# A gated delta recurrence with two MLPs: two steps per stage, coupling products a pair ahead, the first MLP six f-tiles ahead of group 1, the gate's square on ScalarE

## The chip, the core and the metric

The kernel runs on one core of a Trainium2 chip. The core has TensorE (PE, matrix products, with its weight loads shown apart as PEld), VectorE (DVE), ScalarE (ACT), GpSimd (POOL) and SyncE (SP, which here only issues DMAs). Each engine works through its own queue in order; semaphores hold an instruction until another engine's has finished. The metric is the time of one execution on the device in microseconds, median of several runs.

## What is computed

The first part is a delta-rule recurrence over 768 tokens for 4 batches of 8 heads, head size 48. Its output, read as 3072 tokens of 384 features, goes through two MLPs with 2048 hidden features.

```python
for t in range(S):                       # S = 768, per batch and head
    y[t]  = q[t] @ state                 # state is 48 x 48
    v_old = state.T @ k_n[t]             # k_n: k divided by its norm
    state = state + beta[t] * outer(k_n[t], v[t] - v_old)
h = x @ w_in1                            # (3072, 384) @ (384, 2048)
g = where(h >= 1, h, where(h <= -1, 0, (h + 1)**2 / 4))
x = g @ w_out1
h = x @ w_in2
out = (h * clip(h + 3, 0, 6) / 6) @ w_out2
```

## The kernel before

**Recurrence.** The sequence is cut into chunks of 64 tokens (`C`). A step `t` is one chunk of one batch with its 8 heads, so there are `NT` = 48 steps. Two chunks of all four batches make a group of `SL` = 8 steps, and there are `NG` = 6 groups. Inside a chunk the recurrence becomes a triangular system; each 64x64 unit is split into two 32x32 diagonal blocks and an off-diagonal one. For a whole group at once VectorE inverts the diagonal blocks of all heads (`inv_step`, lines 624 to 651: four transposes into `Nb`, one scaling, 31 pairs of a product and an addition, one scaling of `Tb`; then four transposes in `invert_out`, line 681, to `TH` and `XH`). The gram matrices k k^T that it needs come from `gram` (line 266) and are copied from PSUM to `KK` by ScalarE (`gram_out`, line 483). The norms of k come from `squares` on POOL and `norm` on VectorE with a square root on ScalarE.

**One step on TensorE.** `state_product` (line 293) gives k S and q S into bank `P`, `masked` (283) gives q k^T into bank `Q`, `cross_a` and `cross_b` (303, 313) are the two coupling products for the off-diagonal block, `update_product` (322) gives U, `output_and_state` (335) gives the output and the state's increment, `transpose_y` (351) brings the output into the layout of the MLP's input. `P` belongs to the state product and output, `R` to couplings, update and state increment, `Q` in turn to masked products, grams and transposes, which `take_q` (261) arranges by a wait. ScalarE copies most results from PSUM; VectorE subtracts (`state_product`, 717), adds to the state (`state`, 726), applies the mask (`masked`, 712) and makes the low half of the transposed output (`transposed`, 735).

**MLP 1.** It runs a group behind: in group g the tile of group g-1 (512 tokens) is worked. A tile has `NF` = 16 f-tiles; an f-tile is 9 matmuls in `hidden` (361) into one of two banks and 9 in `project` (377) into three `ybank`s. Every factor is a sum of a high and a low half in fp32r, which makes three products of each. The gate's values go from the hidden bank to `ua` and `ub` on ScalarE (537), then on VectorE to `gp`, `gf`, and to the halves `ghi` and `glo` (743). Weights are split once by ScalarE and POOL (`split_w`), stored to `wsplit` and loaded from there for later tiles.

**Order.** All queues are written out by hand. Each of a group's 8 steps has two f-tiles between its parts on TensorE: hidden, coupling a, the first two thirds of a projection, coupling b, its last third, transpose and update, hidden, output and state, a projection. VectorE calls `fill` between the passes of a gate; each call takes some of the 68 steps of the next group's inverse. `invert_out` stands at the end of a group, ahead of the next one's first coupling, as `XH` is a single buffer.

**Stages.** Loads and the first inverse; group 0 of the recurrence alone (its masked products and all grams of groups 0 and 1 are made ahead, beside the first inverse); groups 1 to 5 with tiles 0 to 4 of MLP 1; then a second program (from line 938) with the last tile of MLP 1 and MLP 2, with four hidden banks and each projection two f-tiles behind.

Of the kernel before, what the change touches and what calls it, by code (L numbers as in the profile page):

```python
# [21 lines left out]
GB = SL // 2  # L22
KCR = 4
KR = 64 + D
RING = 4
INV = 68
FIRST_INV = 2


def gated_delta_then_two_mlps(nc, gram_in, chain_in, k_block, beta, consts, w_mlp1, w_mlp2, out):  # L30

# [8 lines left out]
    with ExitStack() as ctx:  # L40
# [23 lines left out]
        ub = [sb(f"ub{i}", [128, TT]) for i in range(2)]  # L64
        gp = sb("gp", [128, TT])
# [6 lines left out]
        def cb(name, shape):  # L72
# [4 lines left out]
        kg = [cb(f"kg{i}", [128, 2 * NP * C]) for i in range(GB)]  # L77
        kc = [cb(f"kc{i}", [128, KQ + 2 * PW]) for i in range(KCR)]
        vn = [cb(f"vn{i}", [128, PW]) for i in range(2)]
        KK = [cb(f"KK{i}", [128, NU, C]) for i in range(2)]  # L80
        MT = [cb(f"MT{i}", [128, NP, C]) for i in range(2)]
        XH = cb("XH", [128, NU, C])
        TH = cb("TH", [128, NU, HC])
        Sst = cb("Sst", [128, B, NP * 2 * D])
        Rs = [cb(f"Rs{i}", [128, PW]) for i in range(2)]
        Us = [cb(f"Us{i}", [128, PW]) for i in range(2)]
        Fs = [cb(f"Fs{i}", [128, NP * HC]) for i in range(2)]
        Yt = [cb(f"Yt{i}", [128, PW]) for i in range(2)]
# [7 lines left out]
        gam = cb("gam", [128, HC])  # L96
        nnat = [cb(f"nnat{i}", [128, HC]) for i in range(2)]
# [5 lines left out]

        x1_all = x1[:, :, :].rearrange("p g n -> p (g n)")
        at_mt = 2 * GB * KQ
        at_kq = at_mt + NU * C
        x1_k = x1_all[:, 0:at_mt].rearrange("p (b c) -> p b c", c=KQ)
        x1_mt = x1_all[:, at_mt:at_kq].rearrange("p (u c) -> p u c", c=C)
        x1_kq = x1_all[:, at_kq:at_kq + (SL - KCR) * KQ].rearrange("p (s c) -> p s c", c=KQ)

        ybank = [bank(f"ybank{i}") for i in range(KC)]
        hbank = [bank(f"hbank{i}") for i in range(2)]
        P = bank("P")
        Q = bank("Q")
        R = bank("R")
# [6 lines left out]
        kq_ld = sem("kq_ld")  # L122
        norm_ld = sems("norm_ld", 2)
        kg_ld = sems("kg_ld", GB)
        kc_ld = sems("kc_ld", KCR)
# [5 lines left out]
        xh_rdy, vn_rdy, kc_seen = sem("xh_rdy"), sem("vn_rdy"), sem("kc_seen")  # L131
# [6 lines left out]
        h_mm, u12_sb, ghi_sb, glo_sb, pr_mm, acc_sb = (  # L138
            sem(x) for x in ("h_mm", "u12_sb", "ghi_sb", "glo_sb", "pr_mm", "acc_sb"))
        xs_hi, xs_lo, out_st = sem("xs_hi"), sem("xs_lo"), sem("out_st")  # L140
        dve_own, inv_own, pool_own = sem("dve_own"), sem("inv_own"), sem("pool_own")
        gp_own, gf_own = sem("gp_own"), sem("gf_own")
# [32 lines left out]
        def first_banks(t):  # L175

            return ((P, R), (ybank[0], ybank[1]))[t % 2]

# [5 lines left out]
        def _(e):  # L184
            def load_chain(t):
                if t >= KCR:
                    e.wait_ge(sd_mm, t - KCR + 1)
                tile, q = t // B, t % B
                e.dma_start(kc[t % KCR][:, :], chain_in[(tile * B + q) * 128:(tile * B + q + 1) * 128, :])\
                    .then_inc(kc_ld[t % KCR], 16)  # L190
# [13 lines left out]
            def load_gram(g):  # L204
                for j in range(GB):
                    if g > 2:
                        e.wait_ge(gram_mm, GB * (g - 1) + j + 1)
                    e.dma_start(kg[j][:, :], gram_in[(g * GB + j) * 128:(g * GB + j + 1) * 128, :])\
                        .then_inc(kg_ld[j], 16)
# [12 lines left out]

            e.dma_start(ident[:, :], consts[:, 0:128]).then_inc(con_ld, 16)
# [4 lines left out]
            for t in range(KCR):  # L228
                load_chain(t)
            load_first_k(2)  # L230
            e.dma_start(x1_kq, chain_in[KCR * 128:SL * 128, 0:KQ].rearrange("(s p) c -> p s c", p=128))\
                .then_inc(kq_ld, 16)
# [3 lines left out]
            for t in range(KCR, SL + 2):  # L236
                load_chain(t)
            for g in range(1, NG):
                for s in range(SL):
                    if s == 0 and g + 1 < NG:  # L240
                        load_gram(g + 1)
                        load_norm(g + 1)
                    if SL * g + s + 2 < NT:
                        load_chain(SL * g + s + 2)
                    for F in (NF * (g - 1) + 2 * s, NF * (g - 1) + 2 * s + 1):
                        if F + 2 < NF + 2:
                            store_pair(F)
                        if F + 2 < NF:
                            load_w(F + 2)
                        if F + 4 >= NF:  # L250
                            load_half(e, F + 4, 0)
                        if F + 3 >= NF:
                            load_half(e, F + 3, 1)
# [4 lines left out]
        def _(e):  # L258
# [14 lines left out]
            def gram_q(n):  # L273
                e.wait_ge(kg_ld[n % GB], 16 * (n // GB - 1))
                take_q()
                gram(n, Q, kg[n % GB])
                q_free[0] = (gram_sb, n + 1)

            def chain_rows(t):
                e.wait_ge(kc_ld[t % KCR], 16 * (t // KCR + 1))  # L280
                e.sem_inc(kc_seen, 1)  # L281

            def masked(t, rows):
                take_q()
                for p in range(NP):
                    for a, ck, cq in ((0, 0, C), (64, C, 0)):
# [319 lines left out]
        def _(e):  # L606
# [184 lines left out]
            def nothing():  # L791
                pass
# [353 lines left out]
```

## Time and profile before

| | us |
|---|---|
| median of 3 runs | 1160.59 (1160.19 to 1163.53) |
| the profiled execution, whole | 1161.85 |
| its span, first to last instruction | 1160.1 |
| TensorE busy with matmuls | 1075.4 (93%) |
| VectorE busy | 810.0 (70%) |
| ScalarE busy | 385.5 (33%) |
| GpSimd busy | 131.4 (11%) |
| mean granted TensorE clock | 0.945 of 2.4 GHz |

The shares are averages over stages with different limits, so they say little by themselves. Matmuls overlap each other and their ends are modelled; the distance from the start of one to the start of the next is the better measure of TensorE. Idle time of an engine that isn't the limit of its stage costs nothing.

### The profile page before, as it was taken

Reading aid. Unit: us, or ns where it says so; the run is one execution under the profiler, and the core shown is the slowest. Engines: PE = TensorE matmul, PEld = TensorE weight load, DVE = VectorE, ACT = ScalarE, POOL = GpSimd, SP = SyncE. Lnnn points to the kernel's source line nnn. Section 1 sums busy time; section 2 is a strip of 40 time slices with the busy share of each in tenths; the row PEclk is TensorE's granted clock in tenths of the full one; section 3 lists DMA queues with packets and bytes.
Section 4 is the critical chain, followed back from the end, with each engine's and each line's share of the span. In section 5 each row is a group of like instructions: output and inputs, shape, how many; then the busy total and the mean of one; then the engine's idle time right before and its main releaser. Section 6 shows DMA issues by size and latency. Waiting matters only on the chain. (4 is left out here: it accounts for less than half of the span.)

```text
span 1160.1 us, 22232 instructions
## 1 busy us (share of the span) xinstructions
PE 1075.4 (93%) x9424; PEld 857.2 (74%) x9424; DVE 810.0 (70%) x1512; ACT 385.5 (33%) x882; POOL 131.4 (11%) x114
## 2 busy tenths in 40 slices
PE   6069989999999999999989999999999999999998
PEld 5057767677777777777767777788888888888886
DVE  7989799977897788778865549975454444445443
ACT  3033434333333333333333235343333323233322
POOL 1522232210001000100000005320000000000000
PEclk8555999989999999999989999999999999999999
DMA  6015455554455445544545547700000000000000
GB/s 259 0 49 197 167 180 183 180 212 146 149 155 192 142 147 153 189 146 151 156 126 156 154 139 260 242 28 1 28 1 1 28 1 28 1 28 1 28 1 28
DMA packets 43746, 128.51 MB, mean 111 GB/s; under 512 B 5632, under 2 KB 5760, under 8 KB 43648
## 3 DMA queue, kind: packets, MB, share of 16 engines
q1 hardware_dynamic: 43648, 127.09, 33.6%
q8 instruction: 75, 1.23, 0.4%
q14 instruction: 23, 0.19, 0.1%
HBM read 109.77 MB, written 17.30 MB: 110 GB/s over the span
## 5 line engine op out<-in xcount | busy, mean ns | idle before, releaser
L1063 DVE SCALAR_TENSOR_TENSOR gf<-ua,ub 128x512 f32<-128x512 f32 x96 | 66.5, 692 | 196.2 <-ACT ub L1021 196.2
L388 PE MATMUL ybank<-ghi,wpair 128*128 128x512 f32 x240 | 107.3, 447 | 4.8 <-DVE ghi L754 4.8
L372 PE MATMUL hbank<-xhi,wpair 128*128 128x512 f32 x240 | 106.2, 443 | 0.9 <-DVE xlo L740 0.9
L374 PE MATMUL hbank<-xhi,wpair 128*128 128x512 f32 x240 | 97.9, 408 | 0.0
L539 ACT ACTIVATE ua<-hbank 128x512 f32<-128x512 f32 x80 | 47.2, 591 | 150.6 <-PE hbank L374 150.6
L373 PE MATMUL hbank<-xlo,wpair 128*128 128x512 f32 x240 | 97.0, 404 | 0.0
L389 PE MATMUL ybank<-ghi,wpair 128*128 128x512 f32 x240 | 94.6, 394 | 0.0
L1068 DVE TENSOR_TENSOR glo<-gf,ghi 128x512 fp32r<-128x512 f32 x112 | 89.8, 802 | 3.9
L987 PE MATMUL ybank<-ghi,w2hi 128*128 128x512 f32 x216 | 84.1, 389 | 0.0
L988 PE MATMUL ybank<-ghi,w2lo 128*128 128x512 f32 x216 | 84.1, 389 | 0.0
L746 DVE SCALAR_TENSOR_TENSOR gp<-ua 128x512 f32<-128x512 f32 x80 | 58.9, 736 | 34.0 <-ACT ub L540 33.6
L394 PE MATMUL ybank<-glo,wpair 128*128 128x512 f32 x240 | 80.6, 393 | 0.2
L1020 ACT ACTIVATE ua<-hbank 128x512 f32<-128x512 f32 x48 | 28.7, 598 | 142.2 <-PE hbank L974 142.2
L732 DVE TENSOR_TENSOR Sst<-Sst,R 48x192 f32<-48x192 f32 x88 | 30.8, 350 | 59.7 <-PE R L347 58.9
L875 POOL TENSOR_TENSOR vn<-kc,nnat 128x192 f32<-128x192 f32 x48 | 29.9, 624 | 347.4 <-PEq L281 315.3
L649 DVE TENSOR_TENSOR Tb<-Tb,prod 128x31 f32<-128x31 f32 (+15 forms) x155 | 61.6, 397 | 3.0
L992 PE MATMUL ybank<-glo,w2hi 128*128 128x512 f32 x216 | 60.7, 389 | 0.0
L645 DVE TENSOR_TENSOR prod<-Nb,Tb 128x31 f32<-128x31 f32 (+15 forms) x155 | 58.0, 374 | 3.0
L750 DVE TENSOR_TENSOR gf<-gp,ub 128x512 f32<-128x512 f32 x80 | 57.9, 724 | 1.6
L388 PEld LDWEIGHTS ybank<-ghi,wpair 128*128 128x128 f32 x240 | 44.8, 187 | 16.3 <-DVE ghi L754 5.6
L757 DVE TENSOR_TENSOR glo<-gf,ghi 128x512 fp32r<-128x512 f32 x80 | 55.3, 691 | 1.7
L372 PEld LDWEIGHTS hbank<-xhi,wpair 128*128 128x128 f32 x240 | 46.8, 195 | 12.9 <-issue 1.1
(182 smaller groups left out, 2460.1 us busy)
## 6 DMA issues: line engine op xcount, KB each, us to landing
wpair<-wsplit SPq DMA_DIRECT2D x160, 384.0 KB, 3.1
kc<-chain_in SPq DMA_DIRECT2D x48, 448.0 KB, 4.0
wraw<-w_mlp SPq DMA_DIRECT2D x32, 384.0 KB, 4.6
wsplit<-wpair SPq DMA_DIRECT2D x16, 768.0 KB, 4.1
kblk<-k_block SPq DMA_DIRECT2D x6, 768.0 KB, 7.0
out_t<-x SPq DMA_DIRECT2D x6, 768.0 KB, 3.3
kg<-gram_in SPq DMA_DIRECT2D x16, 256.0 KB, 4.7
x<-gram_in SPq DMA_DIRECT2D x2, 768.0 KB, 6.2
```

The costliest lines, as they stand in the source:

```text
L372: e.matmul(hbank[F % 2][:, :], wh[:, 0, c], xhi[x][:, k, :], start=k == 0, stop=False)
L373: e.matmul(hbank[F % 2][:, :], wh[:, 0, c], xlo[x][:, k, :], start=False, stop=False)
L374: m = e.matmul(hbank[F % 2][:, :], wl[:, 0, c], xhi[x][:, k, :], start=False, stop=k == KC - 1)
L388: e.matmul(ybank[k][:, :], wh[:, 1, c], ghi[F % 2][:, :], start=f == 0, stop=False)
L389: e.matmul(ybank[k][:, :], wl[:, 1, c], ghi[F % 2][:, :], start=False, stop=False)
L394: m = e.matmul(ybank[k][:, :], wh[:, 1, c], glo[F % 2][:, :], start=False, stop=f == NF - 1)
L649: m = e.tensor_tensor(tb[:, lo:HC, 0:w], tb[:, lo:HC, 0:w], pr, ALU.add)
L987: e.matmul(ybank[k][:, :], wh[:, 1, c], ghi[f % 4][:, :], start=f == 0, stop=False)
L988: e.matmul(ybank[k][:, :], wl[:, 1, c], ghi[f % 4][:, :], start=False, stop=False)
L992: mm = e.matmul(ybank[k][:, :], wh[:, 1, c], glo[f % 4][:, :], start=False, stop=f == NF - 1)
L1063: e.scalar_tensor_tensor(gi[:, :], ua[i][:, :], 6.0, ub[i][:, :], ALU.min, ALU.mult)\
L1068: e.tensor_tensor(glo[i][:, :], gi[:, :], ghi[i][:, :].bitcast(fp32), ALU.subtract).then_inc(glo_sb, 1)
```

## The change

- Two steps go together (`NQ` = 24 pairs, `GQ` = 4 a group). Every recurrence function works on two steps in one go, with loops over `i in range(2)`: the matmuls are the same ones, the ScalarE and VectorE instructions are half as many and twice as long. Chain rows are loaded two steps at a time.
- `PR` is two PSUM banks, one for each step of a pair: state product and output in the first 384 columns, coupling products in the last 128 (`SPARE`). Update, state increment, masked products, grams and transposes all use bank `Q` one after another; `take_q` waits for the copy of the one before.
- The coupling products of pair q+1 are made inside pair q: `cross_a(q + 1)` behind `update_product(q)`, `cross_b(q + 1)` behind `output_and_state(q)`. `XH` and `gam` have two buffers, `nnat` and the off-diagonal gram part `KO` three.
- `gram_out` writes the diagonal blocks to `KD` and the off-diagonal ones to `KO` with six quarter or half-height copies instead of one; `Nb` is then made by one transpose instead of four. The inverse has 65 steps and 4 closing transposes, all of which can be taken by `fill`. Grams are made two groups ahead: group 2's in group 0, and so on.
- The masked products of group 0, made ahead before, are made inside its pairs.
- MLP 1 is a row of units, 32 a tile: hidden 0, hidden 1, project 0, hidden 2, project 1 and so on, each whole. `place(g, j)` says before which unit each part of a pair goes: 12 units (`LEAD`, six f-tiles) go ahead of group 1, then 5 units a pair in group 1 and 8 in later groups.
- In the lead the VectorE fills take the second 55% of the inverse of group 1 (the first 45% is taken in group 0); later inverses are spread over the 3.85 pairs that end 0.75 of a pair before their group (3.25 pairs in group 1).
- The gate of MLP 1 is three passes on ScalarE, r = relu(0.5 - 0.5 h), relu(1 - r), its square, and on VectorE a maximum with the hidden bank instead of the two passes to `gp` and `gf`. The last tile of MLP 1 in the second program has the same gate. MLP 2's gate is as before.

The places of a pair's parts among the units:

```diff
+        def place(g, j):
+            first = 2 * NF * (g - 1)
+            if g == 1:
+                b = first + LEAD + 5 * j
+                return b, b, b + 1, b + 2, b + 3, b + 4
+            if j == 0:
+                return first - 1, first + 1, first + 2, first + 4, first + 5, first + 7
+            b = first + 8 * j
+            return b, b, b + 1, b + 3, b + 4, b + 6
```

TensorE's queue in group 0 and the lead:

```diff
-            for s in range(SL):
-                if s >= B:
-                    state_product(s, first_banks(s)[0])
...
+            cross_a(0, True)
+            cross_b(0)
+            for q in range(GQ):
+                if q >= 2:
+                    state_product(q)
+                masked(q)
+                gram_q(2 * GB + q)
+                update_product(q)
+                if q + 1 < GQ:
+                    cross_a(q + 1, q < 2)
+                output_and_state(q)
+                if q + 1 < GQ:
+                    cross_b(q + 1)
+                transpose_y(q)
             e.wait_ge(gram_sb, 2 * GB)
+            units_to(LEAD - 2)
+            cross_a(GQ, True)
+            units_to(LEAD)
+            cross_b(GQ)
```

TensorE's queue in groups 1 to 5:

```diff
+                for j in range(GQ):
+                    q = GQ * g + j
+                    s0, kq, gr, up, st, tr = place(g, j)
+                    units_to(s0)
+                    state_product(q)
+                    units_to(kq)
+                    masked(q)
+                    units_to(gr)
+                    if g + 2 < NG:
+                        gram_q(GB * (g + 2) + j)
+                    units_to(up)
+                    update_product(q)
+                    if q + 1 < NQ:
+                        cross_a(q + 1, False)
+                    units_to(st)
+                    output_and_state(q)
+                    if q + 1 < NQ:
+                        cross_b(q + 1)
+                    units_to(tr)
+                    transpose_y(q)
```

ScalarE's gram copies and gate, and its queue in the lead:

```diff
             def gram_out(n, src):
...
-                e.activation(KK[n // GB % 2][:, 2 * NP * j:2 * NP * (j + 1), :],
-                             src[:, :].rearrange("p (u c) -> p u c", c=C), ACT.Copy).then_inc(gram_sb, 1)
+                for quad in range(4):
+                    a, c = HC * quad, HC * (quad % 2)
+                    e.activation(KD[a:a + HC, u, :], blocks[a:a + HC, :, c:c + HC], ACT.Copy)
+                for a in (HC, C + HC):
+                    m = e.activation(KO[g % 3][a:a + HC, u, :], blocks[a:a + HC, :, 0:HC], ACT.Copy)
...
             def gate(F):
...
-                e.activation(ua[F % 2][:, :], hbank[F % 2][:, :], ACT.Relu, scale=0.5, bias=0.5)
-                e.activation(ub[F % 2][:, :], hbank[F % 2][:, :], ACT.Relu, scale=0.5, bias=-0.5).then_inc(u12_sb, 1)
+                u = ua[F % 2][:, :]
+                then(e.activation(u, hbank[F % 2][:, :], ACT.Relu, scale=-0.5, bias=0.5))
+                then(e.activation(u, u, ACT.Relu, scale=-1.0, bias=1.0))
+                e.activation(u, u, ACT.Square).then_inc(u_in, 1)
...
+            units_to(1)
+            norm(2)
+            units_to(LEAD - 2)
+            cross_a(GQ)
```

VectorE's gate, and its queue in the lead:

```diff
             def gate(F, fill):
-                signal(e.scalar_tensor_tensor(gp[:, :], ua[i][:, :], 1.0, ua[i][:, :], ALU.min, ALU.mult))
...
-                signal(e.tensor_tensor(gf[i][:, :], gp[:, :], ub[i][:, :], ALU.add))
...
+                e.tensor_tensor(gf[i][:, :], ua[i][:, :], hbank[i][:, :], ALU.max).then_inc(gf_sb, 1)
+                fill(0.0)
+                e.wait_ge(gf_sb, F + 1)
                 e.tensor_copy(ghi[i][:, :], gf[i][:, :]).then_inc(ghi_sb, 1)
-                fill()
+                fill(0.5)
...
+                            if at[0] < LEAD:
+                                fill_share(1, 0.45 + 0.55 * (at[0] + more) / (LEAD - 3))
+                            else:
+                                fill_at(phase_of(at[0]) + more / 8)
...
+            norm_half(2, 0)
+            units_to(1)
+            norm_half(2, 1)
+            norm(2)
+            units_to(LEAD - 2)
+            finish(1)
```

## Rows read from the trace of the kernel before

**Rows 1.** By stage: stretch, length, busy PE, PEld, DVE, ACT, POOL, clock, DMA.

```profile
57.50:113.80 56.30, 42.64 (x728) 36.47 (x728) 48.83 (x113) 20.53 (x67) 12.75 (x13) 0.50 0.34 111
113.80:246.20 132.40, 122.20 (x1355) 92.08 (x1355) 119.48 (x201) 50.64 (x121) 33.82 (x25) 0.95 0.56 192
246.20:360.70 114.50, 110.83 (x1292) 85.47 (x1290) 95.37 (x194) 38.60 (x104) 10.00 (x13) 0.98 0.52 163
...
589.40:693.00 103.60, 102.38 (x1112) 78.12 (x1112) 56.89 (x111) 33.88 (x95) 3.42 (x6) 0.98 0.47 140
693.00:760.00 67.00, 63.88 (x277) 51.56 (x278) 59.00 (x65) 29.83 (x48) 24.99 (x12) 1.00 0.67 225
...
900.00:1000.00 100.00, 100.00 (x443) 82.72 (x442) 48.03 (x77) 31.13 (x55) 0.00 (x0) 1.00 0.04 17
```

**Rows 2.** TensorE in order of time, group 2: start, us, engine, line, tile, count.

```profile
328.70 0.44 PE L309 MATMUL R<-XH,KK 32*32 32x32 f32 x16
...
341.39 0.40 PE L374 MATMUL hbank<-xhi,wpair 128*128 128x512 f32 x1
341.71 0.44 PE L309 MATMUL R<-XH,KK 32*32 32x32 f32 x16
...
342.42 0.40 PE L389 MATMUL ybank<-ghi,wpair 128*128 128x512 f32 x1
```

**Rows 3.** Waits of TensorE from 125 to 693 us: total us, times, longest.

```profile
PE R L309 <- DVE XH L688: 7.8, 3, 3.4
```

**Rows 4.** VectorE's groups by line and shape, 246 to 360 us: busy, mean ns, idle.

```profile
L746 DVE SCALAR_TENSOR_TENSOR gp<-ua 128x512 f32<-128x512 f32 x16 | 12.0, 751 | 4.4 <-ACT ub L540 4.3
L750 DVE TENSOR_TENSOR gf<-gp,ub 128x512 f32<-128x512 f32 x16 | 11.2, 699 | 0.3
...
L635 DVE STREAM_TRANSPOSE Nb<-KK 32x1024 f32<-32x1024 f32 x4 | 7.9, 1981 | 0.1
...
L691 DVE TENSOR_REDUCE ss<-ksq 128x16 f32<-128x768 f32 x2 | 1.9, 946 | 0.0
```

**Rows 5.** The same view by line, group 1, 113.8 to 246.2 us.

```profile
L649 DVE TENSOR_TENSOR Tb<-Tb,prod 128x31 f32<-128x31 f32 (+15 forms) x31 | 16.5, 534 | 0.5
L645 DVE TENSOR_TENSOR prod<-Nb,Tb 128x31 f32<-128x31 f32 (+15 forms) x31 | 13.9, 448 | 0.5
L750 DVE TENSOR_TENSOR gf<-gp,ub 128x512 f32<-128x512 f32 x16 | 13.3, 831 | 0.3
```

**Rows 6.** TensorE in order of time at the lower clock, start and group 0.

```profile
20.11 1.07 PE L288 MATMUL Q<-kc 48*64 48x64 f32 x16
20.97 1.93 PE L270 MATMUL hbank<-x 48*64 48x64 f32 x32
...
60.19 1.09 PE L331 MATMUL R<-vn,XH 64*64 64x48 f32 x16 [0.74 <-ACT XH L508]
...
61.78 0.77 PE L342 MATMUL P<-Us,x 64*64 64x48 f32 x10
...
63.06 0.64 PE L318 MATMUL ybank<-Fs,TH 32*32 32x32 f32 x16
63.63 0.47 PE L355 MATMUL Q<-ident,Yt 128*128 128x128 f32 x1
...
84.01 2.02 PE L298 MATMUL P<-Sst,kc 112*128 112x96 f32 x8 [1.52 <-DVE Sst L732]
...
113.86 0.77 PE L372 MATMUL hbank<-xhi,wpair 128*128 128x512 f32 x1 [0.92 <-DVE xlo L740]
```

**Rows 7.** ScalarE in order of time at the start.

```profile
8.36 0.60 ACT L486 ACTIVATE KK<-Q 128x512 f32<-128x512 f32 x1 [6.35 <-PE Q L270]
8.98 1.28 ACT L491 ACT_TABLE_LOAD   x1
...
16.31 0.38 ACT L495 ACTIVATE x<-Q 128x256 f32<-128x256 f32 x1 [1.13 <-PE Q L288]
```

**Rows 8.** DMA issues, whole run: queue, count, KB each, us to landing.

```profile
wraw<-w_mlp SPq DMA_DIRECT2D x32, 384.0 KB, 4.6
```

## What the change should do to the time, foretold from these rows

> **What bounds the kernel now.** I read the busy time by stage first, because the kernel has stages with different limits. Until 57.5 us VectorE inverts the first group's matrices. From 57.5 to 113.8 us group 0 of the recurrence runs with no MLP beside it at a granted clock of 0.50, the lower of TensorE's two levels (1.2 of 2.4 GHz), and TensorE is busy 42.6 of 56.3 us. From 113.8 us each group of eight steps runs beside one MLP tile: 132.4 us for group 1 with VectorE busy 119.5, then 114.5 us for group 2 with TensorE busy 110.8 and VectorE 95.4; groups 3 and 4, whose rows are left out, repeat it within 0.2 us, and group 5 takes 103.6 us. The last tile of the first MLP (693 to 760 us) and the second MLP follow; there 443 matmuls stand in 100 us, so one costs 0.226 us and an f-tile (18 of them) 4.07 [rows 1]. So group 0 is a chain at half clock, group 1 belongs to VectorE, and everything later to TensorE.
>
> Next I read TensorE's order of time inside group 2. One step is 13.01 us from one coupling product to the next (328.70 to 341.71). Two f-tiles are 8.1 of it, so the recurrence costs 4.9 us a step. Between the matmul at 341.39 and the second one after the coupling island, 1.03 us pass: two MLP matmuls (0.45), 16 small ones (0.25: their 0.44 less the tail of the last, which MLP work covers), and 0.3 that is only the change of kind, out and back [rows 2]. A step has five such islands, so 1.5 of its 4.9 us is changing and 3.4 is content. Last the waits: at the starts of groups 3 to 5 TensorE waits for the inverse, 7.8 us in three places [rows 3], and the mean clock of group 2's stretch, which holds one such wait, is 0.98 [rows 1].
>
> **The change part by part.**
>
> *Steps in pairs.* All small matmuls stay. Five islands a step become four a pair: state and masked products; update with the next pair's first coupling; output, state and second coupling; transpose. That is twice 3.4 of content, 4 x 0.3 and about 0.4 for four changes of kind inside islands: 8.4 a pair against 9.8 (a change inside an island taken at a third of a full one), so a pair takes 4 x 4.07 + 8.4 = 24.7 and a group 98.8, against 104.1 for eight steps [rows 2]. A gram is 1.93 us at half clock [rows 6], so 1.0 and its changes, 1.3, as an island of its own; four of them stand in groups 0 to 3, one group earlier than now.
>
> *Inverse a group ahead, XH double.* The three group-start waits and their slow clock go: 114.5 less 104.1 and four grams (5.2) leaves 5.2 a group [rows 1, 2]. What is late next is VectorE's queue. It carries 95.4 us in a group of 114.5 now. Sixteen gates lose a pass (0.75 + 0.70 become one maximum, priced 0.70: it reads PSUM, and no row here has 512 columns of that, so 0.7 to 0.9), 12 us; the transposes of Nb go from four of 1.98 to one, 5.9 us [rows 4]. So about 78 in 104 us: it keeps up, but a fill now stands between the maximum and the cast, the norm waits for a square root queued behind six gram copies on ScalarE, and projections queue behind both. I take 9 us of such waits over groups 2 to 5 (0 to 17). Groups 2 and 3 with grams 104, 4 and 5 without 98.9 each, 0.9 for the switch of programs, and 9: 416 us. Now it is 693 - 246.2 = 446.8, plus about 5 us of group 2 that already stand before 246.2 (its first hidden 2.0, a gram 1.3, and state and masked products, half of 2.02 + 1.07 [rows 6]): 452. **Groups 2 to 5: -36** (-45 to -28).
>
> *Start.* The first inverse needs four gram tiles. Each copy becomes six of a quarter width: 256 columns cost 0.38 [rows 7], back to back about 1.9 a tile against 0.60; three tiles lie behind the norm's square root, so +4 us, and the one transpose gives 5.9 back [rows 4]. The masks no longer hold POOL beside the inverse, worth 0 to 3. **Start: -4** (-6 to 0).
>
> *Group 0.* This is the price. The masked products, which now run before 57.5 us beside the inverse, and group 2's grams, which now run in group 1, move into this chain, and all of it goes through the one bank Q, each step waiting for the copy of the one before. At half clock and per pair [rows 6]: masked 2.1, raw copy 0.6 [rows 7], gram 1.9, its six copies 1.9, update 2.1, the next first coupling 1.2 and its copy 0.7, output and state 2 x 1.28, second coupling 1.2, output copy 0.9, transposes about 1.7 (twice 0.47 and the 64-wide passes behind), two copies of 384 columns 1.0, handovers 0.4: 18.3. Four are 73; two state products are 4.0 each, of which 1.4 lies beside the last copies, +5.3; the last pair has no next coupling, -2.3; the first coupling ahead of all 3.6. Sum 79.7 against 56.3 [rows 1]. The clock stays at its lower level, as it does in all of this stage now [rows 1]. **Group 0: +23** (+16 to +28). The first MLP matmul moves from 113.86 [rows 6] to about 133.
>
> *Six f-tiles ahead, and group 1.* TensorE needs 12 units of half an f-tile (24.4), 1.4 for the coupling ahead, 3 for the half clock at first, and four pairs of 5 units, 8.4 and a gram each (80): 109. VectorE has 119.5 busy now in the same stretch [rows 1]. The gates lose 12 (16 x 0.75), the Nb transposes 5.9; the second half of inverse 1 comes in (28 of 62 steps at 0.49, 13.7, and the scaling 1.2 [rows 5]) and group 3's norm (two sums of 0.95 [rows 4] and some 2 of narrow passes): 120. Its idle time is 13 us there now [rows 1]; I add 2 for the start, before the first gate's three ScalarE passes are done, since much of 13 is already such waiting: 135. Less the 5 us that belong to group 2, it is 127 now. **+8** (-14 if TensorE sets it, +18 by the rival below).
>
> The trace has the same VectorE passes longer where POOL is busy: gf is 0.83 in group 1 (POOL 33.8 us) and 0.70 in group 2 (POOL 10.0) [rows 1, 4, 5]. The Trainium skill (GPSIMD Engine Reference, Specifications) says GpSimd shares its SBUF interfaces with VectorE and contends with instructions that have two SBUF inputs; the trace agrees. By it the maximum, with one operand in PSUM, would escape what gf suffers, 16 x 0.13 = 2 us less here; I leave them in, as the row prices them.
>
> *Queues.* On SP the pair loads, gram tiles and norms are now issued between the units of the MLP. The one place where something queues behind a wait is the start of the lead: weight tile 2 is asked for only after the load of pair 5, which waits for the last state product of group 0. A weight tile lands 4.6 us after its issue [rows 8], behind that pair and a store; ScalarE splits it behind the first gate, some 6 us after the first MLP matmul. So 0 to 4 us, and I take 0, as the gate behind it waits for the norm anyway (rival a). On POOL masks, scaling of v and weight splits keep their order.
>
> *Square on ScalarE.* Two passes become three with a wait between each: 0.60 [rows 7] three times, about 1.9 instead of 1.1, and the projection lies two units and two islands later (over 6 us), so TensorE hides it in groups 2 to 5. ScalarE is busy 38.6 of 114.5 [rows 1]; ten more us a group fit. In the last tile of MLP 1 VectorE is busy 59.0 of 67.0 and TensorE 63.9 [rows 1]: one pass less gives up to 3.1 back. **-2** (-3 to 0).
>
> **Sum** -4 + 23 + 8 - 36 - 2 = -11. The span is 1160.1, the profiled execution 1161.85, the median of the runs shown 1160.59. So the span becomes 1149, and 1149.5 us the median.
>
> **Rivals.**
> (a) *VectorE and ScalarE in their order stretch the lead and group 1: slower.* ScalarE's norm of group 2 stands between the first and second gate and waits for VectorE's sums; that costs 5 us. From then on five gates carry 55% of inverse 1, an eighth of it each: a dozen steps of 0.4 or two transposes of 1.95, so 5 us beside 1.9 of their own, where an f-tile takes 4.07; 3 us late five times, and the scaling. The lead takes 50 instead of 29. Group 1 then has 5 units a pair, and its last two pairs hold some 50 us of VectorE work (38 steps, four transposes, six gates, a norm) in 40 of TensorE: 94 instead of 80 with the waits of one queue for the other. Together 144 instead of 135, and the upper 17 us of waits later: -11 + 9 + 8 = +6, 1166. It decides once VectorE's idle and queued time there passes 28 us. For: VectorE is 90% busy in group 1 now. Against: now its waits there cost TensorE only short gaps. 0.23.
> (b) *TensorE sets the pace from the lead on*: the fills spread so well that the stretch takes 115, and later waits are 3: -11 - 20 - 6 = -37, 1124. For: steps of 13.01 hold now with VectorE 83% busy. Against: the sum of VectorE's work. 0.18.
> (c) *The gains are eaten exactly*: group 0 at its +28 and group 1 at +14 leave 0. 0.14.
> (d) *Square is not held with the square root by ScalarE*: four norms each bring two loads of 1.28 [rows 7], 10 us, half of them seen: -11 + 5, 1155, and slower where it meets (a). Now one load serves the whole kernel after 10 us, through copies, roots and rectifiers. The Trainium skill (ScalarE: Activation LUTs, Table sets: the hidden batching unit) says functions go in sets and each switch costs about 2.7 us; the trace shows 1.28 of that. 0.05.
> My forecast, 1135 to 1157: 0.40.
>
> **How the numbers follow.** About 0.3% (3.5 us) is what a measurement can tell from no change. Faster: 0.40 + 0.18 + 0.04 of (d) = 0.62; same: 0.14; slower: 0.23 + 0.01 = 0.24. The range leaves out the lower half of (b) and the far end of (a), where group 0 is long as well: 1126 to 1170.
>
> **What would show it.** First MLP matmul near 133 us (past 138: group 0 is mis-sized; below 128: Q is no chain). Lead and group 1 ending near 268. Pairs of 24.7 us on TensorE in group 5, 26.0 with a gram; no wait for XH at group starts and no fall of the clock in groups 2 to 5. VectorE under 80 us a group. No third table load. I am wrong if the later groups are no shorter than 110 us, or if group 1 eats all that they give.

## The result: slower by 3.15%, and the profile after

The median went from 1160.39 to 1195.91 us, a ratio of 1.0315 (95% interval 1.0275 to 1.0354). The profiled execution took 1195.21 us with a span of 1193.2. So the change costs 35 us where 11 were to be gained. The busy times of the page of the changed kernel:

```profile
PE 1065.2 (89%) x9424; PEld 873.3 (73%) x9424; DVE 692.3 (58%) x1263; ACT 473.0 (40%) x902; POOL 110.9 (9%) x86
```

VectorE does 118 us less than before and TensorE 10 us less, ScalarE 87 us more (40% of the span), in a longer span: TensorE and VectorE have less to do, and wait more. By stage (same columns as [rows 1]): group 0 from 52.4 us, the lead, group 1, groups 2 to 5, the last tile of the first MLP:

```profile
52.40:135.30 82.90, 56.89 (x968) 50.71 (x968) 31.43 (x63) 26.46 (x63) 12.24 (x11) 0.50 0.21 66
135.30:190.00 54.70, 36.17 (x172) 26.03 (x173) 41.16 (x64) 17.32 (x31) 18.68 (x12) 0.81 0.48 169
190.00:287.50 97.50, 83.59 (x1171) 67.49 (x1171) 75.62 (x132) 46.45 (x94) 22.92 (x16) 0.95 0.51 168
287.50:404.20 116.70, 108.60 (x1292) 87.72 (x1289) 79.88 (x154) 53.67 (x109) 7.65 (x8) 0.97 0.54 163
404.20:520.10 115.90, 108.64 (x1290) 87.79 (x1290) 77.81 (x153) 53.56 (x109) 7.61 (x8) 0.97 0.51 153
520.10:625.70 105.60, 101.72 (x1161) 82.78 (x1160) 70.13 (x140) 44.28 (x84) 3.33 (x4) 0.98 0.53 156
625.70:727.00 101.30, 99.88 (x1102) 81.59 (x1102) 43.99 (x75) 43.27 (x80) 2.49 (x3) 1.00 0.50 147
727.00:794.00 67.00, 65.09 (x287) 53.24 (x286) 41.03 (x49) 42.19 (x65) 24.07 (x12) 1.00 0.67 230
```

Set beside the terms of the sum (before by [rows 1] and the prediction's own reckoning of where a group begins):

| term | before | after | measured | foretold |
|---|---|---|---|---|
| start | 57.5 | 52.4 | -5.1 | -4 |
| group 0 | 56.3 | 82.9 | +26.6 | +23 |
| lead and group 1 | 127.4 | 152.2 | +24.8 | +8 |
| groups 2 to 5 | 451.8 | 439.5 | -12.3 | -36 |
| last tile of MLP 1 | 67.0 | 67.0 | 0 | -2 |
| MLP 2 | 400.1 | 399.2 | -0.9 | 0 |
| sum | 1160.1 | 1193.2 | +33.1 | -11 |

Two terms carry the miss: 17 us in the lead and group 1, 24 us in groups 2 to 5. Both lie outside the bounds given for them (-14 to +18, and -45 to -28).

**Groups 2 to 5.** What TensorE waits for there (total us, times, longest), which answers to [rows 3]:

```profile
PE ybank L448 <- DVE ghi L851: 8.9, 5, 3.5
PE ybank L448 <- issue: 6.8, 3, 2.7
PE PR L352 <- DVE TH L721: 4.9, 3, 1.6
```

That is 20.6 us: 15.7 for VectorE's cast of a gate (the row without a releaser is the same matmul, the first of a projection), and 4.9 for `TH`, the last transposition of the inverse. Group 2 by pairs, from one state product to the next (stage columns):

```profile
287.50:318.70 31.20, 28.45 (x335) 23.12 (x332) 21.87 (x49) 14.98 (x30) 2.30 (x2) 1.00 0.63 200
318.70:345.10 26.40, 26.40 (x323) 21.38 (x322) 20.92 (x43) 12.92 (x26) 2.44 (x2) 1.00 0.54 156
345.10:376.80 31.70, 27.98 (x323) 22.49 (x323) 20.90 (x44) 13.15 (x27) 0.83 (x1) 0.95 0.46 138
376.80:404.20 27.40, 25.77 (x314) 20.73 (x313) 16.18 (x21) 12.62 (x26) 2.08 (x3) 0.94 0.51 157
```

The second pair is undisturbed: 26.4 with a gram. The first holds nine units of the MLP instead of eight (its state product stands one unit before the tile), the fourth seven; a unit being 2.03, they should take 28.4 and 24.4. So the first loses 2.8 us, the third 5.3, the fourth 3.0. Group 3 loses 1.9, 5.4 and 3.0 in the same places.

The first pair in order of time. TensorE:

```profile
296.97 1.15 PE L302 MATMUL Q<-kg 48*64 48x64 f32 x32
300.87 0.47 PE L448 MATMUL ybank<-ghi,wpair 128*128 128x512 f32 x1 [2.75 <-issue]
```

VectorE:

```profile
294.82 0.69 DVE L813 TENSOR_TENSOR MT<-Q,mask 128x512 f32<-128x512 f32 x1 [2.77 <-PE Q L335]
...
298.55 0.30 DVE L732 TENSOR_TENSOR Tb<-Tb,prod 128x135 f32<-128x135 f32 x1
298.77 0.94 DVE L791 TENSOR_REDUCE ss<-ksq 128x16 f32<-128x768 f32 x1
299.63 0.68 DVE L848 TENSOR_TENSOR gf<-ua,hbank 128x512 f32<-128x512 f32 x1
300.34 0.43 DVE L851 CAST ghi<-gf 128x512 fp32r<-128x512 f32 x1
```

VectorE idles 2.77 us until it may mask, then does eight operations of the inverse and a sum, and only then the gate that TensorE waits for. The third pair, VectorE:

```profile
351.08 0.17 DVE L800 TENSOR_SCALAR ss<-ss 128x32 f32<-128x32 f32 x1
354.15 0.35 DVE L802 RECIPROCAL nt<-n 128x32 f32<-128x32 f32 x1 [2.90 <-ACT n L544]
...
356.02 0.68 DVE L848 TENSOR_TENSOR gf<-ua,hbank 128x512 f32<-128x512 f32 x1
```

and ScalarE at the same time:

```profile
351.55 1.53 ACT L537 ACTIVATE KD<-Q 32x256 f32<-32x256 f32 x4 [4.29 <-PE Q L302]
353.10 0.76 ACT L539 ACTIVATE KO<-Q 32x256 f32<-32x256 f32 x2
353.89 0.23 ACT L544 ACTIVATE n<-ss 128x32 f32<-128x32 f32 x1
```

VectorE waits 2.90 us for a square root of 0.23 behind six gram copies, does eight narrow passes, and then the gate.

**The lead.** TensorE's waits from 135.3 to 190 us:

```profile
PE ybank L448 <- DVE ghi L851: 6.6, 4, 2.6
PE ybank L453 <- DVE glo L854: 6.2, 3, 3.0
PE PR L352 <- DVE TH L721: 4.7, 1, 4.7
PE hbank L433 <- DVE xlo L841: 1.3, 1, 1.3
```

VectorE between a gate's passes there:

```profile
167.48 0.42 DVE L851 CAST ghi<-gf 128x512 fp32r<-128x512 f32 x1
167.81 2.02 DVE L713 STREAM_TRANSPOSE XH<-Tb 32x1024 f32<-32x1024 f32 x1
169.70 1.26 DVE L854 TENSOR_TENSOR glo<-gf,ghi 128x512 fp32r<-128x512 f32 x1
170.89 0.67 DVE L848 TENSOR_TENSOR gf<-ua,hbank 128x512 f32<-128x512 f32 x1
171.59 1.96 DVE L715 STREAM_TRANSPOSE XH<-Tb 32x1024 f32<-32x1024 f32 x1
```

Each of these slots between two passes takes a 2 us transposition, and TensorE, which has no recurrence to do beside the first ten units of the lead, waits for the pass behind it.

### The profile page after: what moved, and what is told of

Same layout as the page of the kernel before. It is cut to its first block and busy times, and to the rows that moved or that the text cites. A ratio compares the mean times of both kernels' runs of the same rounds, so it can differ in the third digit from the quotient of the medians.

```text
span 1193.2 us, 21826 instructions
## 1 busy us (share of the span) xinstructions
PE 1065.2 (89%) x9424; PEld 873.3 (73%) x9424; DVE 692.3 (58%) x1263; ACT 473.0 (40%) x902; POOL 110.9 (9%) x86
## 5 line engine op out<-in xcount | busy, mean ns | idle before, releaser
L433 PE MATMUL hbank<-xhi,wpair 128*128 128x512 f32 x240 | 101.2, 422 | 1.3 <-DVE xlo L841 1.3
L435 PE MATMUL hbank<-xhi,wpair 128*128 128x512 f32 x240 | 96.8, 403 | 0.0
L1166 DVE TENSOR_TENSOR glo<-gf,ghi 128x512 fp32r<-128x512 f32 x112 | 93.0, 830 | 3.9
L848 DVE TENSOR_TENSOR gf<-ua,hbank 128x512 f32<-128x512 f32 x80 | 54.7, 683 | 67.3 <-ACT ua L599 66.8
L834 DVE TENSOR_TENSOR Sst<-Sst,Q 48x384 f32<-48x384 f32 x48 | 26.4, 550 | 89.2 <-PE Q L404 88.9
L453 PE MATMUL ybank<-glo,wpair 128*128 128x512 f32 x240 | 71.6, 408 | 6.2 <-DVE glo L854 6.2
L728 DVE TENSOR_TENSOR prod<-Nb,Tb 128x31 f32<-128x31 f32 (+15 forms) x155 | 63.9, 412 | 3.8
L453 PEld LDWEIGHTS ybank<-glo,wpair 128*128 128x128 f32 x240 | 47.1, 198 | 18.8 <-DVE glo L854 8.2
L854 DVE TENSOR_TENSOR glo<-gf,ghi 128x512 fp32r<-128x512 f32 x80 | 57.8, 722 | 2.0
L352 PE MATMUL PR<-XH,KO 32*32 32x32 f32 x768 | 18.5, 202 | 43.2 <-DVE TH L721 43.2
```

The lines of the kernel that those rows point to most:

```text
L433: e.matmul(hbank[F % 2][:, :], wh[:, 0, c], xhi[x][:, k, :], start=k == 0, stop=False)
L435: m = e.matmul(hbank[F % 2][:, :], wl[:, 0, c], xhi[x][:, k, :], start=False, stop=k == KC - 1)
L453: m = e.matmul(ybank[k][:, :], wh[:, 1, c], glo[F % 2][:, :], start=False, stop=f == NF - 1)
L1166: e.tensor_tensor(glo[i][:, :], gi[:, :], ghi[i][:, :].bitcast(fp32), ALU.subtract).then_inc(glo_sb, 1)
```

## The experiments

The theory: the changed kernel loses by the *order* of VectorE's queue (and in group 0 of bank Q's), not by its amount of work. The rival: the work is too much for these stretches, and what is moved comes back elsewhere. All times below are medians, but for the last experiment; the changed kernel is 1195.91. The kernel before, run beside each of them, had medians of 1158.89 to 1162.31. Lengths of stages and pairs are those of one profiled execution.

**Inverse of group 1 into group 0.** The diff, in VectorE's queue:

```diff
-                fill_share(1, 0.45 * (q + 0.5) / GQ)
+                fill_share(1, (q + 0.9) / GQ)
                 state(q)
-                fill_share(1, 0.45 * (q + 0.75) / GQ)
                 transposed(q)
-                fill_share(1, 0.45 * (q + 1) / GQ)
+                fill_share(1, (q + 1) / GQ)
```

> The whole inverse of group 1 is put into group 0 (shares 0.9, then 1.0 of each pair's quarter, the large one ahead of the state's addition) where VectorE is busy for 31 of 83 us; none is left for the lead. Theory 'queue order': what made the lead 54.7 us instead of 29 is that the inverse's steps and its four transpositions stand in VectorE's queue ahead of the gate's operations, while in group 0 they meet idle time. Lead about 31 us, group 0 longer by 0 to 4, total 1172 to 1180. Rival 'amount': the steps are on the path wherever they are put; group 0 grows by the 22 us that the lead loses, total 1192 to 1200.

Measured: 1177.74 us. Group 0 and the lead:

```profile
52.40:134.60 82.20, 56.30 (x969) 50.49 (x969) 49.81 (x97) 26.50 (x63) 12.41 (x11) 0.52 0.22 67
134.60:170.90 36.30, 31.24 (x173) 23.76 (x173) 23.05 (x29) 17.10 (x30) 19.02 (x11) 0.88 0.71 251
```

18 us of VectorE's work moved, group 0 took it in its idle time, and the lead lost 18.4 us: order, not amount. The lead's waits went from 18.8 to 6.3 us; TensorE's own time there fell by another 4.9 (36.17 to 31.24) at a clock of 0.88 instead of 0.81. What keeps it above the expected 31 us is mostly two waits for a gate's cast, 3.5 us.

**Order in the first pair.**

```diff
+                    if j == 0:
+                        fill_at(phase_of(kq))
                     masked(q)
-                    fill_at(phase_of(kq))
-                    if ahead and j < 2:
-                        norm_half(g + 2, j)
+                    if j:
+                        fill_at(phase_of(kq))
...
                     state(q)
+                    if ahead and j < 2:
+                        norm_half(g + 2, j)
```

> In the first pair of each group the inverse's steps go ahead of VectorE's masking, where it waits 3 to 4 us for TensorE anyway, not behind it; in the first two pairs the half sum of squares goes behind the state's addition. Theory 'queue order': the gate of the tile's first f-tile no longer stands behind 2.3 to 3.2 us of steps and sum; the first pairs of groups 2, 3 and 4 go from 31.2, 30.3 and 29.4 us to 26 to 27 (25 in group 4), total 1180 to 1188. Rival 'amount': the moved steps delay a later operation by as much; first pairs shorter by under 1 us or the loss seen in the next pair, total 1193 to 1199.

Measured: 1183.70 us. The first pair of group 2:

```profile
288.40:316.80 28.40, 28.40 (x335) 23.16 (x332) 21.78 (x47) 14.99 (x30) 2.30 (x2) 1.00 0.68 215
```

TensorE is busy all of it; groups 3 and 4 have 28.3 and 27.1. My 26 to 27 had overlooked the ninth unit: the whole wait is gone. Group 1 took 99.3 us, 1.8 more than before the move, so a little did come back.

**The rest of the norm later.** At the third pair VectorE does the maximum (`norm_max`) where the norm stood, and the part behind the square root (`norm_rest`) after `state(q)`:

```diff
                     if ahead and j == 2:
-                        norm(g + 2)
+                        norm_max(g + 2)
...
                     state(q)
+                    if ahead and j == 2:
+                        norm_rest(g + 2)
```

> In the third pair of groups 1 to 3 VectorE does only the maximum of the norm at its old place; what needs ScalarE's square root goes behind the state's addition. Theory 'queue order': VectorE no longer waits 2.9 us for a square root that stands behind six gram copies; the third pairs of groups 2 and 3 go from 31.7 and 31.8 us to 27 to 28, and group 1 gains 2 to 4; total 1184 to 1189. Rival 'ScalarE': the gate's three passes stand behind the same six copies, so that the gate is late all the same; third pairs still 30 to 31, total 1193 to 1197.

Measured: 1186.03 us. The third pair of group 2:

```profile
343.90:372.10 28.20, 26.26 (x324) 21.48 (x322) 20.79 (x44) 13.15 (x27) 0.83 (x1) 1.00 0.52 156
```

3.5 us less, and 3.6 in group 3, as the first theory says. Group 1 gained nothing (97.3 us), where 2 to 4 were expected. The gate's three passes on ScalarE still stand behind the six copies. The 1.8 us that remain above 26.4 went only when the rest was moved farther (the work spread, below); with the other moves added but the rest at this place (the four moves together) the third pairs took 29.8.

**Grams of group 2 aside.** In group 0 the grams go to `hbank` and `ybank` (`gram_aside`), so that update and masked copy no longer wait for them:

```diff
                 masked(q)
-                gram_q(2 * GB + q)
+                gram_aside(q)
                 update_product(q)
...
                 transposed(q)
+                gram_out(2 * GB + q, (hbank + ybank)[q])
```

> In group 0 the gram products of group 2 go to banks of the MLP that are free there, not to the one shared bank, and ScalarE copies them behind the transposed output's copy of the pair. Theory 'grams in the chain': group 0's 26.6 us more is for half made by this wait (2.8 us a pair, 4.2 in the first, and part of the 1.1 us ahead of the gram); group 0 from 82.9 to 68 to 72 us, total 1181 to 1186. Rival: ScalarE's 2.3 us of copies then stand ahead of the next pair's masked copy and the chain waits there; group 0 77 to 80, total 1190 to 1193.

Measured: 1171.42 us, about twice the gain expected. Group 0:

```profile
52.60:112.10 59.50, 46.42 (x968) 42.75 (x968) 31.58 (x63) 25.42 (x63) 12.02 (x11) 0.67 0.32 95
```

Of the 23.4 us, 14.4 are the waits that went (11.3 for the copies to `KO`, 3.1 for the masked copy). The others come with TensorE's own time, 46.42 instead of 56.89 for the same matmuls at a clock of 0.67 instead of 0.50. That the clock rose because the waits went is argued from these rows; no run separates it. Nor is it shown that the clock shortened the group: the last two versions below have the same group 0, and at a clock of 0.66 and 0.55 TensorE was busy 47.05 and 51.68 us there, while the group took 62.6 and 63.2:

```profile
52.40:115.00 62.60, 47.05 (x968) 42.95 (x968) 42.09 (x91) 23.93 (x58) 12.72 (x11) 0.66 0.31 94
52.60:115.80 63.20, 51.68 (x968) 47.20 (x969) 41.97 (x91) 24.01 (x59) 12.58 (x11) 0.55 0.29 87
```

**The square back on VectorE.** The old gate (two ScalarE passes from PSUM; product and sum on VectorE) for tiles 0 to 4:

```diff
-                e.tensor_tensor(gf[i][:, :], ua[i][:, :], hbank[i][:, :], ALU.max).then_inc(gf_sb, 1)
+                then(e.scalar_tensor_tensor(gp[:, :], ua[i][:, :], 1.0, ua[i][:, :], ALU.min, ALU.mult))
+                e.tensor_tensor(gf[i][:, :], gp[:, :], ubr[i][:, :], ALU.add).then_inc(gf_sb, 1)
```

> The gate up to the fifth tile as it was: ScalarE makes two passes from PSUM, VectorE makes the product and the sum, so one VectorE operation more (0.75 us) and one ScalarE pass less (0.63 us) for each f-tile; the last tile of the first MLP keeps the square. Theory 'VectorE's queue': what is added there stands ahead of the next operations; lead, group 1 and groups 2 to 4 are 2 to 5 us longer each, total 1200 to 1215: the square on ScalarE was worth that. Rival 'ScalarE': the third pass, behind copies on ScalarE's queue, is what makes the gate late; total 1184 to 1193. No difference (1193 to 1199) would say that the square pays for nothing.

Measured: 1218.18 us, slower by 22 still and beyond the range of the first theory, on its side. The lead and group 1 are 60.5 and 104.9 us, groups 2, 3 and 4 120.4, 121.6 and 106.8: 1 to 7 us longer each. So in the changed kernel this part was worth 22 us; one pass on VectorE, ahead of the passes that TensorE waits for, costs more here than one on ScalarE.

**Group 1 without the steps.**

```diff
+                if g == 2 and 2 <= n < INV - 1:
+                    return
```

> Work left out: the 62 multiplications and additions of the inverse of group 2 (transpositions and scalings stay), which VectorE does in group 1. Theory 'VectorE's queue in group 1': without them TensorE waits little for the masking and the gate there; group 1 from 97.5 to 82 to 87 us, total 1181 to 1186. Rival: TensorE waits in group 1 for what stands in chain in each pair (gram copies, the subtraction of the transposed output), whatever VectorE has besides; group 1 92 to 97, total 1190 to 1196.

Measured: 1187.49 us. Group 1:

```profile
190.80:281.90 91.10, 83.77 (x1172) 67.32 (x1172) 50.82 (x70) 46.50 (x94) 22.90 (x16) 0.94 0.55 180
```

With 25 us of VectorE's work gone, group 1 gives back 6.4 of the 17.5 us above my floor of 80 (TensorE's own time, as the prediction has it): 91.1 us is in neither range, and nearer the rival's. This execution was the slowest of the four, 4 us above their median, so the 6.4 is uncertain by some us. Here the theory of VectorE's queue explains the smaller part. TensorE's waits fall from 14.8 to 8.2 us (2.8 of them for the gram copies, which have one unit of TensorE's other work as cover here), and it is busy 83.8, not 80, at a clock of 0.94. What causes the waits that are left was not tested.

**The four moves together.** Inverse into group 0, first pair, rest of the norm, grams aside.

> The four moves together: inverse of group 1 in group 0, order in the first pair, rest of the norm later, grams of group 2 aside. If the four are separate waits they add up: 18 + 12 + 10 + 24.5 us less than 1195.9, some 1131 (1127 to 1136), group 0 near 60, lead near 35, groups 2 to 5 near 418. Rival: in a group 0 of 60 us VectorE (32 us there, and 18 more) has no idle time left for the inverse; group 0 68 to 72, total 1139 to 1145.

Measured: 1153.40 us, ratio to the kernel before 0.9933 (0.9911 to 0.9955). Group 0:

```profile
52.60:123.00 70.40, 52.30 (x968) 47.57 (x968) 49.69 (x96) 25.52 (x63) 12.59 (x11) 0.55 0.29 94
```

The total is beyond both ranges. Group 0 is on the rival's side: 70.4 us, where the grams aside alone gave 59.5. VectorE has too little idle time there for the whole inverse: TensorE's transpositions of the output wait 8.6 us in three places for the state's addition, against 1.3 with the grams aside alone. TensorE is also busy 52.3 us instead of 46.4, at a clock of 0.55 instead of 0.67. Group 0 is 10 of the 22 us by which the sum misses; 9 more are in groups 2 to 5 (427 us where 418 were expected), where the third pairs take 29.8 us and the waits for `TH` are as before. So the gains do not add up; in group 0 two of them use the same idle time.

**The work spread.** The same, with 0.75 of the inverse of group 1 in group 0 and the rest at the start of the lead:

```diff
-                fill_share(1, (q + 0.9) / GQ)
+                fill_share(1, 0.78 * (q + 0.8) / GQ)
                 state(q)
                 transposed(q)
-                fill_share(1, (q + 1) / GQ)
...
+            fill_share(1, 1.0)
```

The diff is against the four moves together. Besides, the lead's norm goes between later gates, the first hidden product waits for three of the four copied grams (not for one, as the expectation has it), and `norm_rest` goes behind `transposed(q)`.

> The four moves together again, with the work spread over the idle time that the trace of the four shows: of the inverse of group 1 some 0.75 go into group 0, its last scaling and four transpositions to the start of the lead, where VectorE waits 8 us for the first gate; the norm of group 2 goes between later gates of the lead; the first hidden product waits for one copied gram instead of all; the rest of the norm goes behind the third pair's last subtraction. Theory 'queue order': group 0 from 70.4 to 62 to 66 us, the lead 31 to 34, the third pairs of groups 2 and 3 from 29.8 to 27 to 28.5; total 1139 to 1147, faster than the kernel before by 1.2 to 1.9%. Rival 'amount': VectorE has 48 us to do in the 65 us of group 0 and 80 of 100 in group 1, and what is taken from one place comes back in the next; total 1150 to 1156.

Measured: 1143.26 us, 0.9845 (0.9823 to 0.9867). Group 0 62.6 us as expected, and third pairs 26.4, their undisturbed time, though the gate's passes stand behind the copies as before; the lead 37.9 (31 to 34 expected) and group 1 102.5, 5 more than in the changed kernel, so something did come back there.

**Inverses that end earlier.**

```diff
-                    a, b = max(GQ * g - 4.6, GQ), GQ * g - 0.75
+                    a, b = max(GQ * g - 4.6, GQ), GQ * g - (1.1 if g > 2 else 0.75)
```

> The spread version again, with the inverses of groups 3 to 5 ending 1.1 pairs before their group instead of 0.75, so that the last transposition no longer stands between a gate's maximum and its cast just ahead of the coupling product that reads it (TensorE waits 5.0 us there in three places). Theory 'queue order': that wait and the low clock behind it go; fourth pairs of groups 2 to 4 from 27.5, 25.9 and 24.6 to 24.4 to 25 (22.9 to 23.5 in group 4), total 1136 to 1140. Rival: the transpositions, 2 us each, then stand ahead of a gate of the third pair and TensorE waits there; third pairs 28 and more, total 1142 to 1147.

Measured: 1136.93 us, 0.9806 (0.9780 to 0.9831): faster than both kernels, by 22 us and 59 us. The fourth pairs of groups 2 to 4 take 25.3, 25.2 and 22.8 us and the third ones 26.1, 26.2 and 24.9, which is the theory's side. Groups 2 to 5:

```profile
254.90:362.40 107.50, 105.85 (x1293) 86.01 (x1290) 80.90 (x154) 53.83 (x109) 7.61 (x8) 1.00 0.59 177
362.40:469.00 106.60, 105.43 (x1290) 85.81 (x1289) 79.82 (x153) 53.53 (x109) 7.57 (x8) 1.00 0.56 166
469.00:568.90 99.90, 99.90 (x1161) 81.98 (x1160) 70.81 (x140) 44.36 (x84) 3.33 (x4) 1.00 0.56 164
568.90:670.20 101.30, 99.88 (x1102) 81.59 (x1101) 44.00 (x75) 43.25 (x80) 2.50 (x3) 1.00 0.52 148
```

They take 415.3 us together, with VectorE as busy as in the changed kernel (80.9 against 79.9 in group 2) and a granted clock of 1.00. The 24 us came back by moving work inside the queues, none by leaving any out.

**Two waits made on purpose.** On the changed kernel, in group 5, ScalarE makes copies before the gates of f-tiles 6 and 10:

```diff
+                for _ in range({4 * NF + 6: 9, 4 * NF + 10: 14}.get(F, 0)):
+                    then(e.activation(scr[:, :], x1_tile(0)[:, 0:TT], ACT.Copy))
```

> Two waits put in on purpose where there are none: in group 5, whose second and third pairs take 24.9 us each at a granted clock of 1.00, ScalarE makes 9 copies of 512 columns (0.6 to 0.66 us each) before the gate of f-tile 6 and 14 before that of f-tile 10. TensorE has some 4 us of cover there, so it should wait about 2 and about 5.5 us. Theory 'a wait costs twice': behind each wait TensorE runs for a while at the lower clock, so the pairs take 1 to 2 us more than 24.9 and the wait, about 28.5 and 32, with a granted clock of the pair under 1.00. Rival: the clock stays at 1.00 and the pairs are longer by the waits alone, about 27 and 30.5.

Measured, in one run (1205.32 us), the two pairs, and TensorE's waits in them:

```profile
650.90:678.40 27.50, 25.05 (x291) 20.51 (x290) 10.46 (x18) 16.34 (x29) 0.83 (x1) 1.00 0.50 140
678.40:711.90 33.50, 27.74 (x292) 22.36 (x291) 10.72 (x19) 19.49 (x34) 0.83 (x1) 0.90 0.34 97
```

```profile
PE Q L415 <- ACT Yt L579: 8.2, 2, 5.8
```

The waits are 2.4 and 5.8 us (for the output's copy, which stands behind the added ones in ScalarE's queue), the pairs longer by 2.6 and 8.6. So the rival holds for the shorter wait and the theory for the longer one: behind it TensorE took 27.74 us for what it does in 24.9, at a mean clock of 0.90.

## Why the prediction was wrong, point by point

- **Start** (-4): -5.1. Right.
- **Group 0** (+23): +26.6, with the first MLP matmul at 135.35 us where 133 was told. The mechanism was right: one chain through bank Q at the lower clock; taking the grams out of it gave 23.4 us back. The six copies of a gram took 2.29 us (1.53 and 0.76) where I had 1.9, and the first pair's copy also waits for `KD` (TensorE waits 3.9 us for it instead of some 2.5), which I had not counted.
- **Lead and group 1** (+8): +24.8. This step failed, and as rival (a) had it: the lead 54.7 us (it said 50, my floor 29), group 1 97.5 (it said 94). VectorE's work was sized well, 116.8 us against 120; what was mis-sized is its idle time, "Its idle time is 13 us there now" and "I add 2 for the start", which came to 35.4. I carried over an idle time from an order of work in which each gate had a projection, a hidden product and parts of the recurrence between itself and TensorE's need of it; in the lead only the two units are left. In the lead the inverse is worth 18 us (shown), in group 1 its steps some 6.4 (one execution), the rest of group 1 is open.
- **Groups 2 to 5** (-36): -12.3. This step failed too: "I take 9 us of such waits over groups 2 to 5 (0 to 17)". The pairs without a disturbance are 24.9 and 26.4 us, as told (24.7 and 26.0), which makes 410.4 for the four groups; measured were 439.5, so waits and what follows them took 29: 20.6 us of waiting, and some 8 at the lower clock (next point). Groups 2 and 3, at 116.7 and 115.9 us, were no shorter than the 114.5 and 114.4 before, the sign of being wrong that I had named. The places that I named were right (the norm's root behind six copies, the fill inside a gate), but I gave each the share of a nuisance. The largest single place, 5.3 us in group 2 and 5.4 in group 3, is the one that I had named. The first pair, where VectorE first idles and then does steps ahead of a late gate, I had not seen. Moved aside, all of this came back: 415.3 against 416 foretold. That the two meet is partly luck, as the 416 held 9 us of waits and pairs a little too short; the last version waits 4.0 us.
- **The clock.** I told of no fall in groups 2 to 5; it was 0.97, 0.97 and 0.98 in groups 2 to 4. My sum priced a wait at its length. TensorE's busy time in the four groups is 418.8 us after and 411.1 in the last version, so about 8 us are the same matmuls at the lower clock.
- **XH.** The group-start waits of [rows 3] (7.8 us) did not go; they became 4.9 us for `TH`, the last transposition, which the fill put between a maximum and its cast. Ending the inverses earlier removed them.
- **Last tile** (-2): 0. VectorE fell from 59.0 to 41.0 us busy and the stage took 67.0 us as before, with TensorE busy 65.1 of them (63.9 before [rows 1]).
- **The gate.** Its maximum takes 0.68, as priced; three passes take 1.92 in a row. The square was worth 22 us. There is no third table load (two of 1.28 us, as before), so rival (d) is out.
- The other rivals: (b)'s later waits of 3 us are what the last version comes near in groups 2 to 5 (4.0), not the changed kernel; (c) does not hold. Rival (a) gave 1166 and not 1196 because it, too, kept the later waits at 17 us (some 16 of the 30 us), took the lead and group 1 as 144 us instead of 152 (8), and had my group 0 (4).

## What to carry to other kernels

When work is moved in a queue that is served in order, price each slot by what stands behind it, not the queue by its busy share: with VectorE 58% busy over the span, the order of its queue and the use of one shared PSUM bank cost 59 us, which moves alone gave back. Put filler where its engine already waits (ahead of the operation that it waits for), never between the operand of a consumer and that consumer's start; and split an operation that needs another engine's answer, so that the asking comes early and the using late. A wait taken over from a trace holds only for the cover that the old order gave.

## What the runs showed of the hardware

A wait of TensorE can cost more than its length. In group 5 with the added copies, 2.4 us cost 2.6 at a granted clock of 1.00, and 5.8 us cost 8.6: from the last microsecond of that wait (703 us) to 710 us the granted clock was 0.50, the lower level, and the matmuls behind the wait ran at it. The length alone does not decide it. In the run with the first pair's order changed, the fourth pairs of groups 2 and 3 hold the same wait for `TH`, 1.6 and 1.7 us; the one took 25.9 us at 1.00, the other 27.5 at 0.94:

```profile
374.90:400.80 25.90, 24.25 (x315) 19.77 (x314) 16.22 (x21) 12.67 (x26) 2.09 (x3) 1.00 0.55 167
485.70:513.20 27.50, 25.81 (x314) 20.79 (x313) 16.24 (x21) 12.64 (x26) 2.10 (x3) 0.94 0.48 144
```

In the lead of the changed kernel VectorE's steps of the inverse, which have two inputs from SBUF, were held while GpSimd worked in SBUF. A step of 252 columns beside GpSimd's subtraction (142.08 to 144.00 us) took 2.06 us; a step of nearly the same size with GpSimd idle took 0.41:

```profile
142.22 2.06 DVE L728 TENSOR_TENSOR prod<-Nb,Tb 128x252 f32<-128x252 f32 x1
...
146.85 0.41 DVE L732 TENSOR_TENSOR Tb<-Tb,prod 128x247 f32<-128x247 f32 x1
...
206.17 2.08 DVE L851 CAST ghi<-gf 128x512 fp32r<-128x512 f32 x1
```

The first step ends 0.28 us after GpSimd's does, as if held rather than slowed. Three more steps there do the same: they take 1.57, 2.02 and 1.88 us and end 0.25 to 0.28 us after GpSimd's operation beside them. The Trainium skill (SBUF — State Buffer, SBUF: two separate sides) states this as an exclusive lock on the port pair that the two share, held for a whole instruction; the trace agrees. My prediction had taken it as a stretch of 19% over many operations (0.83 against 0.70), which hides that single steps take five times as long. Two inputs from SBUF are not needed for it: in group 1 two of the gate's casts, which have one, took 2.08 (the last line above) and 1.33 us instead of 0.43, and each ended 0.28 us after GpSimd's subtraction beside it. The maximum, with one input from PSUM, took 0.68 us in the mean in the lead and group 1 as in group 2.
